# Window loads of the values issued from GpSimd instead of SyncE

## The edit

SyncE no longer loads the bands. GpSimd loads the bands of tiles 0 and 1 after the identity and before the masks, those of tiles 2 to 5 after the masks, and those of tile t + 6 behind the split of tile t, after a wait on `pv_done` for tile t. The waits on `pv_done` that SyncE still needs before it places block means stand in SyncE's list by themselves. Bytes, shapes and semaphores of the transfers stay as they were.

```diff
--- before.py
+++ after.py
@@ -386,13 +386,6 @@
                 for c in range(CHUNKS):
                     load_chunk(vraw, v, b, c).then_inc(v_in[c], 16)
 
-            def load_windows(t):
-                for a in range(A):
-                    w = A * (t % TPB) + a
-                    lo, hi = max(0, w * HALF - EDGE), min(S, (w + 1) * HALF + EDGE)
-                    at = PREV + lo - (w * HALF - EDGE)
-                    sp.dma_start(vw[at:at + hi - lo, w, :, 0:D], rows(v, t // TPB, lo, hi - lo)).then_inc(vw_in[t], 16)
-
             def place_sums(lo, hi, placed):
 
                 for c in range(CHUNKS):
@@ -412,15 +405,12 @@
             load_q(0)
             load_v(0)
             load_q(1)
-            sp.wait_ge(cleared, 2)
-            load_windows(0)
             load_q(2)
             load_k(CHUNKS)
             sp.wait_ge(built, 4)
             sp.wait_ge(turn_emptied, SUMS_0 + 1)
             place_sums(0, A, sums_in[0])
             load_k(CHUNKS + 1)
-            load_windows(1)
             place_sums(A, A * TPB, sums_in[1])
             load_q(3)
             for t in range(2, TPB):
@@ -428,25 +418,16 @@
                     load_k(CHUNKS + 2)
                 if t == TPB - 2:
                     load_v(1)
-                load_windows(t)
                 load_q(t + 2)
-
-            def load_next_windows(t):
-                sp.wait_ge(pv_done, G * (t - TPB + 1))
-                load_windows(t)
-
-            for t in range(TPB, TPB + 3):
-                load_next_windows(t)
             load_q(TPB + 2)
             sp.wait_ge(turn_emptied, mid_turn(TPB - 1, 0) + 1)
             place_sums(0, A, sums_in[2])
             load_q(TPB + 3)
-            load_next_windows(NT - 3)
-            load_next_windows(NT - 2)
+            sp.wait_ge(pv_done, G * (TPB - 1))
             place_sums(A, A * (TPB - 1), sums_in[3])
             load_q(TPB + 4)
             load_w(0, 0)
-            load_next_windows(NT - 1)
+            sp.wait_ge(pv_done, G * TPB)
             place_sums(A * (TPB - 1), A * TPB, sums_in[4])
             load_q(NT - 1)
 
@@ -510,11 +491,21 @@
         @block.gpsimd
         def _(pool):
 
+            def load_windows(t):
+                for a in range(A):
+                    w = A * (t % TPB) + a
+                    lo, hi = max(0, w * HALF - EDGE), min(S, (w + 1) * HALF + EDGE)
+                    at = PREV + lo - (w * HALF - EDGE)
+                    pool.dma_start(vw[at:at + hi - lo, w, :, 0:D], rows(v, t // TPB, lo, hi - lo)).then_inc(vw_in[t], 16)
+
             pool.memset(ident[:, :], 0.0).then_inc(ident_built, 1)
             pool.wait_ge(ident_built, 1)
             pool.affine_select(out=ident[:, :], in_=ident[:, :], compare_op=ALU.not_equal, fill=1.0,
                                base=0, pattern=[[-1, P]], channel_multiplier=1).then_inc(ident_built, 1)
 
+            pool.wait_ge(cleared, 2)
+            load_windows(0)
+            load_windows(1)
             outer = kx[:, :, :, :].rearrange("p r (b w) c -> p r b w c", b=B)
             pool.memset(outer[:, :, :, 0, PREV:OWN], 0.0).then_inc(built, 1)
             pool.memset(outer[:, :, :, A * TPB - 1, NEXT:SC], 0.0).then_inc(built, 1)
@@ -553,6 +544,9 @@
                                    fill=0.0, base=base_, pattern=pat, channel_multiplier=cm).then_inc(built, 1)
 
 
+            for t in range(2, TPB):
+                load_windows(t)
+
             for t in range(NT):
                 half, nxt = (t + 1) // TPB, t + 1
                 turned = x_turn(nxt, half) if nxt < NT else TURNS - 1
@@ -562,6 +556,9 @@
                 pool.wait_ge(x_high, t + 1)
                 pool.tensor_tensor(xTl[:, :, at], xraw[:, :, :], xTh[:, :, at].bitcast(F32),
                                    ALU.subtract).then_inc(x_split, 1)
+                if t < TPB:
+                    pool.wait_ge(pv_done, G * (t + 1))
+                    load_windows(t + TPB)
                 if TPB <= t < TPB + 3:
 
                     piece = t - TPB
```

## The program it belongs to

```python
B, H, S, D = 2, 8, 768, 64
block, window = 32, 16
k_sum = k.reshape(B, H, S // block, block, D).max(axis=3)
v_sum = v.reshape(B, H, S // block, block, D).mean(axis=3)
scores_l = q @ k.transpose(0, 1, 3, 2) / sqrt(D)      # only where |i - j| < window
scores_s = q @ k_sum.transpose(0, 1, 3, 2) / sqrt(D) + log(block)
a = softmax(concatenate([masked(scores_l), scores_s], axis=-1))
x = a @ concatenate([v, v_sum], axis=2)               # -> 1536 tokens x 512
x = (silu(x @ w_gate) * (x @ w_val)) @ w_out          # dense layer, 1536 wide
out = gate * eom * (relu(x @ w1[e]) @ w2[e])          # e: the expert of the token
```

## Where the time went without the edit

| what | value |
|---|---|
| time, median of 3 runs | 755.93 us (755.13 to 756.9) |
| span of the profiled execution | 752.0 us |
| TensorE matmuls | 622.0 us (83%) |
| VectorE | 276.6 us (37%) |
| ScalarE | 234.0 us (31%) |
| GpSimd | 127.3 us (17%) |
| chain that ended last | PE 73%, SyncE's queue 17%, DMA 5% |

### Its profile

One profiled execution on the slowest core, in us unless ns is written; L12 is line 12 of the kernel. 1 busy time (PEld: TensorE's weight loads), 2 busy tenths in 40 slices (PEclk: granted clock), 3 DMA queues, 4 the chain that ended last, 5 costly groups with the idle time before them and its releaser, 6 DMA issues.

```text
span 752.0 us, 12052 instructions
## 1 busy us (share of the span) xinstructions
PE 622.0 (83%) x4317; PEld 529.3 (70%) x4318; DVE 276.6 (37%) x570; ACT 234.0 (31%) x514; POOL 127.3 (17%) x141
## 2 busy tenths in 40 slices
PE   8984455102449999999999999999987999999995
PEld 4553343102338999999999999999866888888884
DVE  1333333103135444444445444444586900450000
ACT  2242223003134233323333233332250434343431
POOL 2001001101114100000000000000031544554443
PEclk9986666556569999999999999999988999999998
DMA  8224241131421521212121212122144621321110
GB/s 198 59 61 76 62 119 34 32 56 37 93 71 44 171 69 45 81 42 84 42 85 43 85 42 83 42 74 95 57 140 145 217 87 42 126 71 42 42 43 30
DMA packets 82197, 57.56 MB, mean 77 GB/s; under 512 B 33715, under 2 KB 70579, under 8 KB 82164
## 3 DMA queue, kind: packets, MB, share of 16 engines
q1 hardware_dynamic: 79844, 49.78, 24.0%
q0 software_dynamic: 2320, 7.34, 2.9%
HBM read 49.62 MB, written 6.55 MB: 75 GB/s over the span
## 4 chain that ended last, share of the span: by engine, by line
PE 73%; SPq 17%; DMA 5%; DVE 2%; issue 1%; ACT 1%; POOL 0%; POOLq 0%; DVEq 0%; ACTq 0%
SPq L394 10%; PE ps L834 9%; PE ps L836 9%; PE ps L835 9%; PE ps L976 7%; PE ps L977 7%; PE ps L978 6%; PE ps L850 4%; PE ps L851 4%; PE ps L849 4%; SPq L400 4%; DMA qraw<-in_q 4%; PE ps L727 4%; SPq L407 2%; PE ps L673 1%; PE ps L999 1%
## 5 line engine op out<-in xcount | busy, mean ns | idle before, releaser
L834 PE MATMUL ps<-xTh,wh 128*128 128x256 f32 x576 | 163.1, 283 | 0.0
L835 PE MATMUL ps<-xTl,wh 128*128 128x256 f32 x576 | 163.0, 283 | 0.0
L836 PE MATMUL ps<-xTh,wl 128*128 128x256 f32 x576 | 163.0, 283 | 0.0
L834 PEld LDWEIGHTS ps<-xTh,wh 128*128 128x128 f32 x576 | 110.3, 191 | 3.2
L835 PEld LDWEIGHTS ps<-xTl,wh 128*128 128x128 f32 x576 | 110.3, 191 | 3.0
L836 PEld LDWEIGHTS ps<-xTh,wl 128*128 128x128 f32 x576 | 110.6, 192 | 0.0
L673 PE MATMUL ps<-ident,qraw 128*128 128x128 f32 x48 | 11.5, 385 | 81.1 <-DMA qraw<-in_q 80.7
L1384 DVE SCALAR_TENSOR_TENSOR u<-th,ps 128x256 f32<-128x256 f32 x72 | 30.3, 421 | 113.0 <-ACT th L1156 112.9
L1156 ACT ACTIVATE th<-ps 128x256 f32<-128x256 f32 x72 | 27.8, 386 | 137.8 <-PE ps L836 137.8
L673 PEld LDWEIGHTS ps<-ident,qraw 128*128 128x128 f32 x48 | 7.4, 191 | 83.8 <-DMA qraw<-in_q 82.5
L607 POOL TENSOR_TENSOR ringl<-staged,ringh 128x1024 fp32r<-128x1024 f32 x3 | 7.1, 2358 | 309.5 <-ACT ringh L1204 309.4
(11 more groups left out here) (182 smaller groups left out, 1102.2 us busy)
## 6 DMA issues: line engine op xcount, KB each, us to landing
staged<-in_moe_w SPq DMA_DIRECT2D x24, 512.0 KB, 4.2
wraw<-in_moe_w_gate SPq DMA_DIRECT2D x24, 256.0 KB, 3.0
wraw<-in_moe_w_val SPq DMA_DIRECT2D x24, 256.0 KB, 3.4
wraw<-in_moe_w_out SPq DMA_DIRECT2D x24, 256.0 KB, 3.5
vw<-in_v SPq DMA_DIRECT2D x20, 188.0 KB
kraw<-in_k SPq DMA_DIRECT2D x6, 512.0 KB, 5.0
qraw<-in_q SPq DMA_DIRECT2D x12, 256.0 KB, 7.8
vraw<-in_v SPq DMA_DIRECT2D x6, 512.0 KB, 6.6
```

What stands on the lines that cost most here:

```text
L834: pe.matmul(o, wh[:, r, part, col], xTh[:, t, tok], start=(t == 0), stop=False)
L835: pe.matmul(o, wh[:, r, part, col], xTl[:, t, tok], start=False, stop=False)
L836: mm = pe.matmul(o, wl[:, r, part, col], xTh[:, t, tok], start=False, stop=(t == KT - 1))
```

## On the chip

The edit cost 2.1% of the run time.

The change made the kernel slower: 769.36 us (median of 4 runs, 767.83 to 770.84) against 755.53 us (4 runs, 746.05 to 756.9), a ratio of 1.0213 with a 95% interval of 1.0146 to 1.0281. The loss is clear of noise, but the interval does not decide whether it is more or less than 2%. The profiled execution took 769.97 us, its span is 768.0 us.

What follows compares the result with a forecast made beforehand. Up to about 237 us SyncE's queue, held by window loads, was taken as the bound. Between 39 us saved with dear loads on GpSimd and 95 us with cheap ones it took 66 us, hence 690 us, range 655 to 735 us.

Steps and rivals of the forecast that it cites:

- SyncE's queue bounds the attention: Up to about 237 us window loads hold SyncE's queue, about 5.3 us each, and TensorE idles; ending this earlier shortens the kernel equally.
- The price of a load on GpSimd: GpSimd's descriptor writing for one window: about 1 us if a fixed price, 5.8 us if it goes by rows.
- The sum: At 5.8 us a load: masks done at 75 us, six tiles to 156 us, six more to 198 us; 39 us saved.
- The way to the other side: Window loads costing GpSimd some 12 us each delay masks, splits and values; attention beyond 300 us, kernel about 850 us; slower: 0.11.
- TensorE's own pace of 7 to 8 us a tile: In the attention, with loads at 1 to 3 us each, TensorE's own chain of 7 to 8 us a tile sets the pace.
- the attention's end near 140 us at a cheap load: With loads at 1 to 3 us each on GpSimd, attention ends near 140 us in place of 237 us: 95 us saved.
- 24 x 5.26 = 126 us: SyncE's queue time freed by taking 24 window transfers of 5.26 us each from it: 126 us.
- from 237 to 140 us: The attention's end moved earlier when loads are cheap on GpSimd, counted as 95 us saved.

## Review

### Why the prediction was wrong

I forecast 690 us and 66 us of gain; the kernel took 769.36 us, 2.1% more than before. Point by point:

- **SyncE's queue bounds the attention, and freeing it brings the dense layer forward: right.** The chain of waits from 100 to 237 us lay on SyncE's queue for 75%, and in the changed kernel it has left the chain. Half the band loads moved to GpSimd gave 723.99 us. And with bands of 96 rows for 94, on SyncE, the queue was held for 1.0 us a band in place of 5.3 us (medians), the first multiplication of the dense layer started at 118.9 us in place of 228.8 us, and the kernel took 644.55 us.
- **The price of a load on GpSimd is what it takes to issue, 1 to 5.8 us: the step that failed.** The sum had GpSimd paced by its own work, so that the first tile's result was split at 75 us, and left out the wait until loads have landed. The issue was inside the range, 3.1 us. But the load is not over then. The transfers of 94 rows drain slowly, and GpSimd stops with two of them under way until they have landed: alone a pair took 15.4 to 16.3 us and beside key loads 21.1 us; in the changed kernel the pairs stand 20.2 us apart, with GpSimd idle for 138.7 us before its loads, and the first split came at 113.3 us. That is 10.1 us a load and 12 x 20.2 = 242 us for all, and the dense layer starts at 243.8 us. If GpSimd's loads set the pace from the start, the break-even price is 228.8 / 24 = 9.5 us a load, an estimate from these numbers.
- **The way to the other side was named too, but as a price of GpSimd's own work at 12 us a load**, and given 11 in 100. Its effect was right, masks, splits and values all held up; the cause was the drain. The row I read the price from was a gather of 128 rows (not the only software-issued transfer in that trace, as I wrote: 13 scatters took 1.02 us each): it shows the issue of a transfer that divides well, and says nothing of the drain of one that doesn't.
- **What made the drain slow: 94 is twice a prime.** A load of 94 rows from SyncE's queue kept 2.2 of the 16 DMA engines busy, one of 95 rows 5.1; the small packets of GpSimd's queue fit the same division. By GpSimd, issued and landed alone, 94 rows took 9.9 us, 95 rows 5.6 us and 96 rows 3.7 us. With the changed kernel's order kept and the 94 rows of a band made 95 it took 660.06 us, made 96 it took 646.23 us, and cut into 80 + 14 rows it took 648.06 us (in each of these the four bands of 79 rows became 80 or 64 + 15 as well). The main cause of the slowdown is thus that 94 rows, dear on SyncE's queue (5.3 us each in a row), are dearer on GpSimd's (about 8 us each in a row, alone), where issue and landing come one after the other, and that GpSimd, unlike SyncE, has splits waiting behind them: ScalarE waited 110.4 us for them. The move by itself costs little: at 96 rows GpSimd (646.23 us) and SyncE (644.55 us) have overlapping intervals, and the dense layer starts 3.6 us later; with 80 + 14 rows it starts 8.0 us later, and SyncE's two quicker runs (636.13 and 636.43 us) lie 12 us below GpSimd's. So some of the 15.0 us lost may be the move's own; no run parts them at 94 rows.
- **TensorE's own pace of 7 to 8 us a tile, and the attention's end near 140 us at a cheap load: right in kind.** With 96-row bands on GpSimd the pairs stood 7.4 to 7.8 us apart (the last 5.0) and the dense layer began at 122.5 us. The gain forecast was there to be had, but by the shape of the transfers, not by their engine.

Two slips in the working changed little. 24 x 5.26 = 126 us takes a median 24 times; the 24 holds add up to 105 us. And from 237 to 140 us are 97 us, not 95.

The hint was in the profile before, in SyncE's queue (start, length):

```profile
108.44 6.00 SPq L394 DMA_DIRECT2D vw<-in_v  x2
114.48 9.85 SPq L407 DMA_DIRECT2D qraw<-in_q  x1
...
166.86 0.44 SPq L407 DMA_DIRECT2D qraw<-in_q  x1
```

The same load of a query tile, 1,024 pieces, held the queue for 0.44 us, or for 9.85 us right behind a band of 79 rows (632 pieces, the second of the two at 108.44 us). The longest hold of a band, 9.99 us, is likewise that of the one right behind a band of 79 rows, which held the queue for 1.5 us itself. So the length of a row in this queue is for the most part the drain of the transfer ahead of it, and where fewer pieces make a longer wait, it is not a matter of how many pieces there are. I took the 5.3 us as the price of writing 752 descriptors and carried it over to the other engine.

Left open: how much GpSimd can have under way by which rule, whether the 352 small packets slow anything, and why two transfers of 4 heads a band came to 736.92 us.

### What to carry to other kernels

Before moving a transfer to another issuing engine, ask why it holds its queue: compare its time with that of a transfer of more pieces, look at the transfer ahead of it in the queue, and choose a number of rows with a large divisor up to 16, by over-reading a row or two or cutting 94 into 80 + 14. (Over-reading needs room for the extra rows and nobody who reads them.) Here that took 14 to 15% off the kernel on either engine, where the move alone cost 2%. The busy time of an issue is not its price: read the landing, and how many may be under way before the issuer stops, since everything behind it in that engine's list stops too.

### What the runs showed of the hardware that I had not expected

- One row more or less changes a load of 94 rows by a factor: 6.95 us at 94, 3.70 at 95, 2.63 at 96, 12.52 at 97 rows on SyncE's queue.
- GpSimd stops inside a list of loads that have no wait: after one of 97 rows, after two of 94, after six of 95 (the last two once it had stopped a first time), never in eight of 98. The profile shows it only as idle time with the releaser "issue".
- A software-issued load of 94 rows moves 400 packets, one of 96 rows 64; the issue takes 2.8 us against 0.78 us, and 2.8 us also for 47 rows: it goes by the pieces that fall to the busiest engine.
- A row of SyncE's queue can show the drain of the transfer ahead: a query tile took 0.44 us, and 9.85 us behind a band of 79 rows.
- The Trainium skill, page DMA: Bandwidth & Descriptors, section Issuing engines are not separate DMA queues, says that spreading transfers over issuers saves only the sequencer's own time. For 96 rows the runs agree (646.23 and 644.55 us); for 94 rows the issuer mattered, 769.36 against 755.53 us.
